# Attention and two feed-forward layers on one core: another order for the first tile, scores in quarter arrays, an earlier clamp in the second layer

## What was changed

Transfers of the first tile go through one queue in a new order (those of v left ACT's queue); q tiles lose their zeros. In place of one 128-row matmul for two heads, a score is made of 64x64 corners of the array; the scores lie in two PSUM banks, which the transposed probabilities and the values' products of later pairs share. The value sums are made in four groups of 32 columns and move behind the fifth pair; the second batch's move ahead of FFN1's loop. Matmuls on a constant tile are added at the start. POOL takes over the hi parts of w_in's first four chunks, and ACT those of w_out in FFN2. FFN2 clamps h at 20 from PSUM ahead of the exponential (before: the exponential's result at exp(20)), with three buffers for it and two for the inverse; results have 12 buffers.

```diff
-            for p in range(NP):
-                load_k(0, p)
-                load_q(2 * p)
-                load_q(2 * p + 1)
-            load_w(0)
-            load_w(1)
-            sp.wait_ge(vsum_sb, 1)
...
+            load_k(0, 0)
+            load_q(0)
+            load_k(0, 1)
+            load_q(1)
+            load_q(2)
+            load_q(3)
+            load_v_rows(0, 0)
+            load_k(0, 2)
+            load_q(4)
+            load_v_rows(0, 1)
+            load_q(5)
+            load_v_early(0)
+            load_k(0, 3)
+            load_q(6)
+            load_q(7)
+            for j in range(1, FIRST):
+                load_v_early(j)
+            for m in range(3):
+                load_w_in(m)
+            load_keys_q(FIRST)
+            load_v(FIRST)
+            load_w_out(0)
+            load_v_rows(1, 0)
+            load_v_rows(1, 1)
...
         def s_bank(j):
-            bank = 0 if j < FIRST and j % 2 else 6
-            return ps[:, bank, 0:KEYS].rearrange("r (i k) -> r i k", i=NB)
+            return ps[:, 6:8, 0:2 * KC].rearrange("r h (u k) -> r h u k", u=2)
...
-                if 2 <= j <= FIRST:
-                    pe.wait_ge(masked, NB * (j - 1))
-                if j > FIRST:
+                if j > 0:
                     pe.wait_ge(masked, NB * j)
...
-                for i in range(NB):
-                    last = nc.tensor.matmul(s_bank(j)[:, i, :], q_tile(j)[:, i, :, :].rearrange("r h q -> r (h q)"),
-                                            keys_tile(j)[:, i, :], start=True, stop=True)
+                for u in range(2):
+                    for h in range(2):
+                        for e in range(2):
+                            rows, i = slice(h * D, (h + 1) * D), 2 * u + e
+                            last = nc.tensor.matmul(s_bank(j)[e * QB:(e + 1) * QB, h, u, :], q_tile(j)[rows, i, :],
+                                                    keys_tile(j)[rows, i, :], start=True, stop=True)
...
+                    for p in range(NP):
+                        last = nc.tensor.matmul(vsum_bank(b)[p * BLOCK:(p + 1) * BLOCK, :], average[:, c, :],
+                                                v_rows[b][c // (VC // 2)][:, c % (VC // 2), p * P:(p + 1) * P],
+                                                start=(c == 0), stop=(c == VC - 1))
...
                 if j > FIRST:
+
+                    pe.wait_ge(masked, NB * min(j + 2, PAIRS))
                     pe.wait_ge(pt_sb, j)
...
+            def keep_busy(count):
+
+                for _ in range(count):
+                    nc.tensor.matmul(ps[:, 3, 0:P], warm[:], warm[:], start=True, stop=True)
+
+            pe.wait_ge(warm_set, 1)
+            keep_busy(WARMUP)
+            for i in range(FIRST + 1):
+                scores(i)
+                if i < len(FILL):
+                    keep_busy(FILL[i])
+                if i >= 2:
+                    transpose_probs(i - 2)
+                if i == 4:
                     sum_values(0)
...
+                for j in VALUES[i]:
+                    weigh_values(j)
+            weigh_values(6)
+            transpose_probs(7)
+            first_product(0, 0, 2)
+            scores(FIRST + 1)
+            weigh_values(7)
+            first_product(0, 2, 4)
+            first_product(1)
+            sum_values(1)
...
                 if n < 2 * STEPS:
-                    act.wait_ge(h_mm, n + 1)
-                    act.wait_ge(g_ready, n - 1)
-                    nc.scalar.activation(tmp_b[n % 2][:], h_bank(n), ACT.Exp).then_inc(e_ready, 1)
-                if m == LAG1 - 1:
-                    copy_finished(STEPS - 1)
+                    act.wait_ge(clamped, m + 1)
+                    nc.scalar.activation(nn[:], nn[:], ACT.Exp).then_inc(e_ready, 1)
...
+            def clamp(n):
+                dve.wait_ge(h_mm, n + 1)
+                nc.vector.tensor_scalar(tmp_b[n % 3][:], h_bank(n), 20.0, None, ALU.min).then_inc(clamped, 1)
+
+            g_cos(STEPS - 1)
+            clamp(STEPS)
             for n in range(STEPS, 2 * STEPS + 1):
                 m = n - STEPS
-                e = tmp_b[n % 2]
                 if m < STEPS:
-                    if m == 0:
-                        g_cos(n - 1)
+                    e = tmp_b[n % 3]
                     dve.wait_ge(e_ready, m + 1)
-                    nc.vector.tensor_scalar(e[:], e[:], math.exp(20.0), None, ALU.min).then_inc(dve_step, 1)
-                    steps[0] += 1
-                    e_clamped = steps[0]
-                if m == LAG1 - 1:
-                    x2_lo_part(NT - 1, range(4))
+                    nc.vector.scalar_tensor_tensor(out=e[:], in0=e[:], scalar=2.0, in1=e[:],
+                                                   op0=ALU.add, op1=ALU.mult).then_inc(nn_ready, 1)
+                if n == LAST - 1:
+                    clamp(LAST)
```

More of the change, by code:

```diff
@@ L121, in attention_ffn @@
         ksum = place("ksum", [P, B, NP, NS])[0]
-        vsum = place("vsum", [P, DM])[0]
-        q_ring = [place(f"q_ring{i}", [P, NB, 2, QB])[0] for i in range(2)]
+        vsum = [place(f"vsum{b}", [P, P])[0] for b in range(B)]
+        q_ring = [place(f"q_ring{i}", [P, NB, QB])[0] for i in range(2)]
         v_ring = [place(f"v_ring{i}", [P, NB, P])[0] for i in range(2)]
@@ L141, in early @@
             return a
-        q_early = [early(f"q_early{j}", [P, NB, 2, QB]) for j in range(FIRST)]
+        q_early = [early(f"q_early{j}", [P, NB, QB]) for j in range(FIRST)]
         v_early = early("v_early", [P, FIRST, NB, P])
@@ L146, in attention_ffn @@
         probs_early = early("probs_early", [P, NB, KC])
-        probs_t.append(early("probs_t1", [P, NB * P]))
+        probs_t += [early(f"probs_t{i}", [P, NB * P]) for i in range(1, TURNS)]
         assert spot[0] <= chunk_at[14]
@@ L164, in attention_ffn @@
                  place("g2_lo2", [P, T], F32R, at=arg_at[0])[0]]
-        result = [place(f"result{i}", [P, DM], at=at)[0] for i, at in enumerate(arg_at[1:] + g1_hi_at)]
+        result = [[place(f"result{t}_{i}", [P, DM], at=x_at[t] + i * KB2)[0] for i in range(4)] for t in range(NT)]
         assert late + 9 * KB2 <= nc.sbuf_usable_end
@@ L207, in x_part @@
             t, p, half = PAIR[j][:3]
-            return x[t][p][:, half * NB * QB:(half + 1) * NB * QB]
+            return x[t][p][:, half * NB * QB:(half + 1) * NB * QB].rearrange("r (u c) -> r u c", u=2)
         def tile_ends(n, lag):
@@ L268, in attention_ffn @@
         block = ctx.enter_context(nc.Block())
[L271 to L275, removed]
         def vsum_part(b, p, copies):
-            return vsum[b * D:b * D + NS, p * P:(p + 1) * P].unsqueeze(1).broadcast_to([NS, copies, P])
+            return vsum[b][p * BLOCK:p * BLOCK + NS, :].unsqueeze(1).broadcast_to([NS, copies, P])
         @block.sync
@@ L321, in load_w, with load_v_early @@
                 load_w_out(m)
-            for p in range(NP):
-                load_k(0, p)
-                load_q(2 * p)
-                load_q(2 * p + 1)
-            load_w(0)
-            load_w(1)
-            sp.wait_ge(vsum_sb, 1)
[L330 to L336, removed]
+            def load_v_early(j):
+                sp.dma_start(v_early[0:WIN, j].rearrange("r i d -> r (i d)"), vw[j]).then_inc(v_in[j], 16)
+            load_k(0, 0)
[22 more added lines that the diff above has]
+            load_v_rows(1, 1)
+            load_keys_q(FIRST + 1)
+            load_v(FIRST + 1)
+            load_w_in(3)
+            load_w_out(1)
+            load_w_in(4)
+            load_w_out(2)
+            load_w_out(3)
+            load_w_out(4)
+            load_w(5)
             for p in range(NP):
                 load_k(1, p)
-            v_rows_load(sp, 1)
-            for c in range(4, FIRST):
-                load_w(c)
+                if p % 2:
+                    load_w(6 + p // 2)
             sp.wait_ge(o_mm, FIRST)
@@ L434, in _ @@
             for side in (-1, 1):
-                for h in range(2):
-                    m = mask[h * QB:(h + 1) * QB, :, 0:WIN]
+                for e in range(2):
+                    m = mask[e * QB:(e + 1) * QB, :, 0:WIN]
                     ins = nc.gpsimd.affine_select(out=m, in_=m, compare_op=ALU.is_ge, fill=MASKED,
@@ L442, in _ @@
                 pool.wait_ge(mask_step, steps[0])
[L444 to L447, removed]
+            nc.gpsimd.memset(mask[0:QB, 0, 0:REACH], MASKED).then_inc(mask_set, 1)
+            nc.gpsimd.memset(mask[QB:P, 2, WIN - REACH:WIN], MASKED).then_inc(mask_set, 1)
+            pool.wait_ge(mask_set, 2)
+            for j in range(2):
+                gather_keys(j)
+                add_maxima(j)
             link(nc.gpsimd.memset(ident[:], 1.0))
@@ L455, in _ @@
             link(nc.gpsimd.affine_select(out=sums, in_=sums, compare_op=ALU.is_ge, fill=0.0,
-                                         base=0, pattern=[[P, VC], [-BLOCK, NS]], channel_multiplier=1))
```

(137 more changed lines are left out.)

172 lines of the change are left out of this document (89 added, 83 removed).

## The program it belongs to

```python
# attention: window of 16 to each side, and 24 block summaries of 32 tokens
k_sum = k.reshape(B, H, nb, 32, D).max(axis=3)
v_sum = v.reshape(B, H, nb, 32, D).mean(axis=3)
scores_l = where(abs(i - j) < 16, scale * q @ k.T, -1e9)
scores_s = scale * q @ k_sum.T + log(32)
a = softmax(concat([scores_l, scores_s]))          # denominator + 1e-9
x = (a @ concat([v, v_sum])).transpose(0, 2, 1, 3).reshape(1536, 512)
# FFN1
h = x @ w_in1;  x = (h * cos(h)) @ w_out1
# FFN2
h = x @ w_in2
sp = where(h > 20, h, log1p(exp(minimum(h, 20))))
out = (h * tanh(sp)) @ w_out2
```

## Where the time went without the edit

| | before |
|---|---|
| time, median of 3 runs | 642.94 us (639.32 to 647.06) |
| time of the profiled execution | 645.1 us |
| its span | 643.0 us |
| PE busy | 608.7 us (95%) |
| PEld busy | 481.4 us (75%) |
| DVE busy | 464.3 us (72%) |
| ACT busy | 308.0 us (48%) |
| POOL busy | 255.1 us (40%) |
| moved by DMA | 42.22 MB |

### Its profile

How to read it: one execution, slowest core, us unless ns; L and a number is a source line. 1 busy time by engine, 2 the same in 40 slices (tenths; PEclk the granted TensorE clock), 3 DMA queues, 4 the chain that set the end, 5 groups by cost and what they waited for, 6 DMA issues and landing times.

```text
span 643.0 us, 8428 instructions
## 1 busy us (share of the span) xinstructions
PE 608.7 (95%) x3000; PEld 481.4 (75%) x3000; DVE 464.3 (72%) x837; ACT 308.0 (48%) x617; POOL 255.1 (40%) x242
## 2 busy tenths in 40 slices
PE   3989899999999999999999978999999999999986
PEld 3465677778888888888888856777787777777764
DVE  2667787686677666588877678777778877777775
ACT  2565566654766555233333543444454444544442
POOL 4446666662112212148999553222222222222221
PEclk9979899999999999999999999999999999999998
DMA  9899131122111210023222200000010000100001
GB/s 305 258 356 350 48 111 45 44 59 75 45 44 45 69 37 0 17 65 99 98 93 84 70 0 1 0 2 2 0 66 0 1 1 1 67 0 1 0 1 65
DMA packets 29848, 42.22 MB, mean 66 GB/s; under 512 B 10864, under 2 KB 13168, under 8 KB 29808
## 3 DMA queue, kind: packets, MB, share of 16 engines
q1 hardware_dynamic: 28624, 38.55, 18.6%
q10 hardware_dynamic: 1184, 3.15, 1.5%
HBM read 37.36 MB, written 3.15 MB: 63 GB/s over the span
## 4 chain that ended last, share of the span: by engine, by line
PE 41%; issue 31%; POOL 10%; DVE 8%; ACT 6%; DMA 2%; SPq 0%; POOLq 0%; ACTq 0%; DVEq 0%
PE ps L608 18%; POOL g_lo L429 9%; PE ps L569 6%; PE ps L571 6%; PE ps L570 6%; PE ps L513 2%; DMA q_early<-q_dram 2%; PE ps L544 1%; ACT probs L675 1%; PE ps L496 1%; DVE arg L846 1%; PE ps L528 1%; ACT arg L758 1%; ACT L739 1%; ACT L754 1%
## 5 line engine op out<-in xcount | busy, mean ns | idle before, releaser
L569 PE MATMUL ps<-x_hi,win_hi 128*128 128x512 f32 x384 | 154.6, 403 | 0.0
L571 PE MATMUL ps<-x_hi,win_lo 128*128 128x512 f32 x384 | 151.4, 394 | 0.0
L570 PE MATMUL ps<-x_lo,win_hi 128*128 128x512 f32 x384 | 150.7, 392 | 0.0
L429 POOL TENSOR_TENSOR g_lo<-g_raw,g_hi 128x512 fp32r<-128x512 f32 x47 | 60.6, 1288 | 197.3 <-ACT g_hi L708 197.3
L425 POOL TENSOR_TENSOR g_lo<-arg,g_hi 128x512 fp32r<-128x512 f32 x48 | 65.5, 1364 | 120.7 <-ACT g_hi L705 120.7
L774 ACT ACTIVATE tmp_a<-tmp_b,bias_two 128x512 f32<-128x512 f32 x48 | 34.8, 724 | 148.0 <-DVE tmp_b L903 148.0
L886 DVE TENSOR_SCALAR tmp_b<-tmp_b 128x512 f32<-128x512 f32 x48 | 52.1, 1085 | 60.5 <-ACT tmp_b L767 60.5
L758 ACT ACTIVATE arg<-arg,bias_halfpi 128x512 f32<-128x512 f32 x48 | 34.8, 724 | 116.2 <-DVE arg L846 116.1
L571 PEld LDWEIGHTS ps<-x_hi,win_lo 128*128 128x128 f32 x384 | 72.5, 189 | 16.5
L569 PEld LDWEIGHTS ps<-x_hi,win_hi 128*128 128x128 f32 x384 | 72.7, 189 | 16.1
L608 PE MATMUL ps<-wout_hi,g_hi 128*128 128x512 f32 x188 | 75.9, 404 | 9.1 <-POOL g_lo L429 7.9
(11 more groups left out here) (82 smaller groups left out, 996.1 us busy)
## 6 DMA issues: line engine op xcount, KB each, us to landing
win_raw<-w_in_dram SPq DMA_DIRECT2D x32, 256.0 KB, 3.2
wout_raw<-w_out_dram SPq DMA_DIRECT2D x32, 256.0 KB, 3.6
q_ring<-q_dram SPq DMA_DIRECT2D x16, 256.0 KB, 3.0
k_t<-k_dram SPq DMA_DIRECT2D x8, 400.0 KB, 6.8
keys_ring<-kw_dram SPq DMA_DIRECT2D x16, 192.0 KB, 2.9
v_ring<-vw_dram SPq DMA_DIRECT2D x16, 192.0 KB
out_dram<-result SPq DMA_DIRECT2D x12, 256.0 KB, 2.3
q_early<-q_dram SPq DMA_DIRECT2D x8, 256.0 KB, 13.3
```

The source lines that it names most:

```text
L429: nc.gpsimd.tensor_tensor(g2_lo[n % 3][:], g_raw[n % 2][:], g2_hi[n % 3][:].bitcast(F32), ALU.subtract).then_inc(g_lo_done, 1)
L569: nc.tensor.matmul(dst, win_hi[c][:, k, :], x_hi[t][k][:], start=(k == 0), stop=False)
L570: nc.tensor.matmul(dst, win_hi[c][:, k, :], x_lo[t][k][:], start=False, stop=False)
L571: last = nc.tensor.matmul(dst, win_lo[c][:, k, :], x_hi[t][k][:], start=False, stop=(k == KD - 1))
```

## A guess before measuring

TensorE, filled by the FFN products, was taken as the bound, so only its gaps and work between products could go: 642.9 - 16 (front) - 1 (scores) - 4 (FFN2 buffers and clamp) = 622 us, range 612 to 633.

## On the chip

Faster: a run takes 1.4% less time than it did.

The changed kernel takes 634.56 us (median of 4; 632.34 to 636.58), beside 643.3 us (639.32 to 647.06) for the kernel before in the same comparison: a ratio of 0.986, 95% interval 0.981 to 0.991. It is faster by 1.4%, where 622 us was forecast with a range that ended at 633.

The account below looks back on a forecast made before the run.

Parts of the forecast that it names:

- a chain that TensorE then carries: From the front into FFN1: the 16 us gained all lie at the front of a chain that TensorE then carries.
- 16 us at the front, from 68 to 52 us: Start of FFN1's first second product: from 68.15 us to about 52 us by halved q, reordered transfers and later value sums.
- the first scores' wait of 10.95 us: Kernel start: the first scores wait 10.95 us for the first q tile, counted among the front's removable gaps.
- the 7.19 us of the value sums: Front: twelve matmuls of the value sums take 7.19 us at the queue's head; to come later, in four column groups.
- 1 us was forecast: Scores on quarter arrays, over the 16 interleaved pairs: 1 us counted as gained.
- between 3 lost and 5 gained: Range for the scores over 16 interleaved pairs: 3 us lost to 5 us gained, depending on how the array parts overlap.
- the better of the two estimates: Sixteen score records a pair: 1.1 us if halves overlap, about half of it if quarters do (the better); before 0.90.
- The rival in which the corners run one behind the other: Scores: 0.90 us becomes 1.8 (22 us), shared banks add 16 us, 660 us in all; slower by over 1%: chance 0.04.
- 4 us forecast: FFN2 and the gap before it: third exp buffer, clamp ahead of the exponential and second inverse buffer return 4 us.

## Afterwards

### Why the prediction was wrong

**What the time is.** The kernel became faster by 1.4% (643.3 to 634.56 us, ratio 0.986, interval 0.981 to 0.991); 622 us had been forecast, 3.3% faster. The main cause of the gain is the front: the sixth second product of FFN1 begins its last matmul 12.2 us earlier. The main cause of the shortfall is the order of the transfers, at two places of like size. Half of the 12.2 us was given back one step later: with one wait of the transfer queue moved behind the next pair's keys, and nothing else, the seventh step fell from 12.98 to 6.75 us, 4.75 us of that were left at the 41st product, and the kernel took 631.13 us. And the front itself came short: with its two waits for transfers taken away as well, in a kernel that leaves the spread of the first tile's value sums out, another 4.0 us were there at the 41st product, and the kernel took 624.88 us.

**Step that failed first: "a chain that TensorE then carries".** The forecast took every microsecond gained ahead of FFN1's loop as gained for good. It wasn't checked what else sets the pace of the next steps. SyncE issues transfers strictly in order, and waits for the last of the second batch's key maxima before it may overwrite those keys with weights; the keys and q of pair 13 come behind that. In the kernel before the wait ended at 85.99 us and pair 13's scores were due at about 106.7, so it cost nothing. The change brings the scores' turn to 94.7 us, and puts VectorE's key maxima two steps later: the last one ended at 89.22, the weights went out first, pair 13's q was issued at 93.06 and landed 4.87 us later, at 97.93. TensorE waited 3.3 us, and its next first product then ran at 0.43 us a matmul in place of 0.23 (granted clock 0.50 from 98 to 104 us, the lower level, 1.2 GHz). Together that is the 6.1 us.

**Step that failed second: 16 us at the front, from 68 to 52 us.** The product came at 59.4 us. The forecast set the first scores' wait of 10.95 us and the 7.19 us of the value sums against these 16, and both did come down: the scores started 8.7 us earlier (5.61 us, before 14.32) and the value sums took 1.5 us. What it left out is the wait behind them. The value product of the first pair stood still at 26.6 us (before 27.0): the first of the four small transfers that spread the value sums took 9.1 us in place of 2.7, beside a queue that had everything already issued. Holding back the transfers behind the first tile's values cut TensorE's wait from 8.7 to 5.4 us, so that about 3 us of it are due to those transfers; the first tile's values were still landing then, and what of the rest is theirs is not shown. The Trainium skill, "DMA: Bandwidth & Descriptors", section "Issuing engines are not separate DMA queues", says that transfers from different engines run on the same 16 DMA engines and interleave. This case agrees, by those 3 us and by a DMA share of 1.09 and 1.06 in the two windows from 20 to 40 us.

Nor was that wait the only one. With the first tile's values made independent of the sums, the tile was done 6.8 us earlier and the product only 1.3 us, as pair 10's q then landed at 51.7 us, behind weights that weren't needed yet. With pair 10's keys and q also issued earlier, the product started 12.6 us ahead of the kernel before, and the sixth product 16.1; that kernel, with the later stall gone too, took 624.88 us (ratio 0.972). That 16.1 is so near to the 16 of the forecast is luck: the forecast stood at the first second product, where 12.6 came, and the other 3.5 lie in steps that it didn't count (the first product at a higher clock, and the low part of g, for which TensorE no longer waits). What it missed was the order of the transfers, twice. What stays ahead of that product is mostly VectorE's and ScalarE's work on pairs 8 to 10.

The matmuls that keep TensorE busy don't explain the front: without them the product started 1.4 us later, less than the 2.5 us by which the fronts of two kernels with the same front differed, and the time was 635.22 us. The clock fell to 0.62 and 0.53 between 20 and 40 us in spite of them.

**The scores: the side was right, the sum another.** 1 us was forecast, set between 3 lost and 5 gained; about 1.6 were measured. The four corners do run side by side, as the better of the two estimates had it: sixteen records in 0.57 us, 36 ns each for 120 columns, where eight whole-array records took 0.88. But of the 0.31 us a pair 0.19 go at once to the first matmul behind them, 0.43 us in place of 0.24; 0.12 us are left. The steps show the same, 6.75 us in place of 6.87, in twelve of those between the third and the 27th, and in the seventh once its stall is gone. The Trainium skill, "TensorEngine Tiling (Array Packing)", section "Key Properties", says that a change of tiling mode drains TensorE. The 0.19 us agree. The rival in which the corners run one behind the other, 660 us, is excluded by the same records.

**The end of FFN1, left out of the sum: 2.1 us lost.** ScalarE took over the hi parts of the second layer's w_out, and makes them and those of w_in behind its cosine. So GpSimd stands 1.63 us for the first of these copies and splits the weights just ahead of the low part of g, where before it split them right behind it. That moves GpSimd's instructions against VectorE's. VectorE's instruction with two SBUF operands starts 0.24 us into one of GpSimd's in place of 0.98 us, and takes 1.61 us in place of 0.87. In both traces each of these instructions that starts within one of GpSimd's with two SBUF operands ends 0.55 to 0.57 us after that one has ended, and the others take 0.69 us. VectorE and ScalarE form a loop from step to step, which is now 5.88 us long and sets the pace in six steps, where TensorE's 5.53 us did. The Trainium skill, "SBUF — State Buffer", section "Who interferes with whom", says that a VectorE instruction with two SBUF inputs contends with a GpSimd instruction that reads SBUF. The trace agrees, and VectorE's instructions with an operand in PSUM stay at 0.69 us in both. Neither the copies' place nor GpSimd's order was changed in a run, so this cause rests on the two traces.

**The second layer: 4 us forecast, about 3 measured.** The change to FFN2 gained 1.6 us and the rest of the layer, its tail above all, 1.5. TensorE's waits for GpSimd's low part, of which 4 us were to go, fell only from 7.9 to 6.9 us. Between the FFNs VectorE's and ScalarE's chain of one step is still longer than TensorE's step of 5.55 us (7.67 and 6.45 us at the third and fourth); it is made of their instructions one behind the other, which more buffers don't shorten. What each of the buffers and the clamp brought wasn't tried.

### What to carry to other kernels

When a change makes one engine arrive earlier, list every release that the next steps need, with the time at which it came and the time at which it will be needed: pair 13's q, issued at 90.2 us and needed at 106.7, became q issued at 93.1 and needed at 94.7, after a gain of 12 us and a delay of 3. In an in-order transfer queue, put nothing that waits ahead of something that will be needed sooner, and issue late-needed bulk behind small transfers on which a chain hangs, but in time for its own turn: held back by some 12 us, the weights became the next delay and the time stayed at 634.51 us. Price a change of array shape with the instruction behind it: 0.31 us saved was 0.12 us gained.

### What wasn't expected of the hardware

Sixteen 64x64 matmuls of 120 columns in four corners of the array take 0.57 us, and the first 128x128 matmul behind them 0.43 us in place of 0.24. The first of the same four transfers took 2.7 us on the chain behind an almost empty queue (DMA share 0.40 and 0.14 in the next two us) and 9.1 us beside a full one. VectorE's instruction with two SBUF operands took from 0.68 to 1.80 us within one execution: 0.69 us by itself, and where it started within a GpSimd instruction with two SBUF operands, until 0.55 us after that one's end. The same one with an operand in PSUM took 0.69 us throughout.
